# Smaller, earlier operand loads in the opening of an attention and two-MoE-layer kernel

**Trace summary.** The page is one execution under the profiler, slowest core; times in us unless marked ns, Lnnn a source line. Parts: engine busy times, 40 slices in busy tenths (PEclk is TensorE's granted clock), DMA queues, the critical chain, the costliest instruction groups (busy, mean ns, idle before and its releaser), DMA issues.

```text
span 715.6 us, 12902 instructions
## 1 busy us (share of the span) xinstructions
PE 708.2 (99%) x4718; PEld 678.1 (95%) x4718; DVE 477.4 (67%) x848; ACT 410.4 (57%) x842; POOL 391.2 (55%) x400
## 2 busy tenths in 40 slices
PE   8999999999999999999999999999999999999998
PEld 7879999999999998999999999999999999999998
DVE  5987777767777777746966554645555699754650
ACT  6997777677777776674634343344433487245340
POOL 3785554544455455885848976849566947300000
PEclk9999999999999999999999999999999999999999
DMA  8826654655555435224223423505226765896812
GB/s 321 293 104 220 218 210 177 201 197 207 194 177 189 177 133 179 84 95 154 89 104 107 168 95 107 184 30 185 85 101 243 266 231 193 319 324 207 278 67 89
DMA packets 57562, 125.25 MB, mean 175 GB/s; under 512 B 4768, under 2 KB 31136, under 8 KB 57504
## 3 DMA queue, kind: packets, MB, share of 16 engines
q1 hardware_dynamic: 55392, 121.33, 48.3%
q10 hardware_dynamic: 2112, 3.15, 1.3%
HBM read 75.04 MB, written 34.21 MB: 153 GB/s over the span
## 4 chain that ended last, share of the span: by engine, by line
PE 94%; DMA 3%; DVE 2%; ACT 0%; issue 0%; POOL 0%; SPq 0%; POOLq 0%
PE banks L693 37%; PE banks L854 18%; PE banks L679 15%; PE banks L644 12%; PE banks L630 4%; DMA early<-in_early 2%; PE banks L665 2%; PE banks L596 2%; PE banks L597 2%; PE banks L615 1%; PE banks L577 1%; DMA ln_bits<-solu 1%; PE banks L613 0%; DVE stats L1260 0%; PE banks L663 0%
## 5 line engine op out<-in xcount | busy, mean ns | idle before, releaser
L693 PE MATMUL banks<-xs_hi,w_hi 128*128 128x384 f32 x504 | 169.5, 336 | 0.0
L693 PE MATMUL banks<-xs_hi,w_lo 128*128 128x384 f32 x504 | 169.3, 336 | 0.0
L693 PE MATMUL banks<-xs_lo,w_hi 128*128 128x384 f32 x504 | 169.1, 336 | 0.0
L693 PEld LDWEIGHTS banks<-xs_hi,w_hi 128*128 128x128 f32 x504 | 94.7, 188 | 0.5 <-DVE xs_lo L1291 0.3
L693 PEld LDWEIGHTS banks<-xs_lo,w_hi 128*128 128x128 f32 x504 | 94.7, 188 | 0.0
L693 PEld LDWEIGHTS banks<-xs_hi,w_lo 128*128 128x128 f32 x504 | 94.7, 188 | 0.0
L679 PE MATMUL banks<-lnt_hi,wout_hi 128*128 128x256 f32 (+1 forms) x288 | 85.2, 296 | 0.0
L854 PE MATMUL banks<-lot_hi,wo_hi 128*128 128x384 f32 x252 | 84.7, 336 | 0.0
L854 PE MATMUL banks<-lot_hi,wo_lo 128*128 128x384 f32 x252 | 84.5, 335 | 0.0
L854 PE MATMUL banks<-lot_lo,wo_hi 128*128 128x384 f32 x252 | 84.4, 335 | 0.0
L872 ACT ACTIVATE g_sum<-banks 128x384 f32<-128x384 f32 x84 | 41.2, 490 | 74.6 <-PE banks L693 58.5
(11 more groups left out here) (116 smaller groups left out, 1723.4 us busy)
## 6 DMA issues: line engine op xcount, KB each, us to landing
lot_raw<-unit_scratch SPq DMA_DIRECT2D x63, 384.0 KB, 4.7
qk_raw<-in_qk SPq DMA_DIRECT2D x28, 768.0 KB, 4.1
unit_scratch<-st_sums SPq DMA_DIRECT2D x18, 576.0 KB, 4.8
ln_bits<-solu SPq DMA_DIRECT2D x30, 256.0 KB, 2.5
fold_bits<-fold SPq DMA_DIRECT2D x28, 256.0 KB, 2.3
unit_scratch<-st_even SPq DMA_DIRECT2D x18, 384.0 KB, 2.5
unit_scratch<-st_odd SPq DMA_DIRECT2D x18, 384.0 KB, 3.2
w_raw<-in_wb SPq DMA_DIRECT2D x12, 512.0 KB, 3.5
```

The source lines that it names most:

```text
L693: last = mm(ps[n % 2], w_of[l][:, k * P:(k + 1) * P], x_of[r][:, k * HALF:(k + 1) * HALF], start=start and k == 0 and i == 0, stop=k == 1 ...
```

**Timings so far.**

| | before |
|---|---|
| median time | 719.08 us |
| time of the profiled execution | 717.54 us |
| its span | 715.6 us |
| PE busy | 708.2 us (99%) |
| DVE, ACT, POOL busy | 477.4, 410.4, 391.2 us |
| share of PE in the chain that ended last | 94% |

**Computes.**

```python
# q, k, v: (4, 8, 576, 64); window 128, a slope for each head
scores = where(mask, q @ k.T / sqrt(64) + bias, -1e9)
attn = exp(scores - max(scores)); attn = attn / (sum(attn) + 1e-9)
x = (attn @ v) as (2304, 512)
h = x @ w_in                                   # w_in: 512 x 1024
solu = h * softmax(h)
ln = (solu - mean) / sqrt(var + 1e-6) * g_ln
x = ln @ w_out                                 # w_out: 1024 x 512
out = (silu(x @ w_gate) * (x @ w_val)) @ w_out2  # 512 x 1536, 1536 x 512
```

**Modification.** Operand tiles of the opening have 80 rows instead of 128 (the rows left out are zeros), so a load has 320 KB instead of 512. The mask is a load of its own, issued by ScalarE. Tile 2 gets an operand memory of its own, and its loads are issued further ahead; tile 3 then takes the part of tile 0. The two tiles that a score needs no longer lie side by side, so the scores of tiles 2 and 3 are made with 128 columns at a time; those of the first group of tile 2 go to spare banks. The scores of tile 2 stand ahead of `attend(0, 0)` and the product with `w_in` in TensorE's order. The fillers go from 17 to 7. The product with `w_in` waits for the high part of x first, for the low part only where it reads it. GpSimd's low part of a piece is made in four parts of 256 columns.

```diff
@@ -73,6 +73,7 @@
 E_Q = ((0, 1, 4, 5), (13, 14, 15, 16))
 E_K = ((2, 3, 6, 7), (9, 10, 11, 12))
 E_MASK, E_SLOTS = 8, 17
+E_ROWS = 80
 WRITTEN = 11
 POOL_GAINS = (5,)
 ACT_GAINS = tuple(n for n in range(CM, 8) if n not in POOL_GAINS)
@@ -86,7 +87,7 @@
         eng.wait_ge(semaphore, value)
 
 
-def layers_kernel(nc, first_d, early_d, qk_d, v_d, wa_d, wb_d, wo_d, const_d, out_d):
+def layers_kernel(nc, first_d, mask_d, early_d, qk_d, v_d, wa_d, wb_d, wo_d, const_d, out_d):
     x2_d = nc.dram_tensor("x2_scratch", (P, CM, TOK), F32, kind="Internal").ap()
     u_d = nc.dram_tensor("unit_scratch", (BLOCKS, 7, LOTS, P, 2, HALF), F32, kind="Internal").ap()
     with ExitStack() as ctx:
@@ -147,6 +148,7 @@
         fold_bits = at("fold_bits", SPARE, [P, 2, 4, P], F32R)
         unit = at("unit", SPARE + 4608, [P, P], F32R)
         early = [at(f"early{g}", W_AT0 + 4 * E_SLOTS * P * g, [P, E_SLOTS, P]) for g in range(2)]
+        early2 = [at(f"early2_{g}", OUT1 + 40960 + 4096 * g, [P, 8, P]) for g in range(2)]
         stage = at("stage", W_AT0 + 8 * E_SLOTS * P, [P, STAGES, PIECE])
 
 
@@ -190,9 +192,9 @@
             c, j = ORDER[n]
             return st_odd[PAIRS.index(n) % 2] if c % 2 else st_even[j]
 
-        const_in = sem("const_in")
+        const_in, mask_in = sem("const_in"), sem("mask_in")
         stage_in = [sem(f"stage_in{n}") for n in range(STAGES)]
-        early_in = [[sem(f"early_in{n}{g}") for g in range(2)] for n in range(2)]
+        early_in = [[sem(f"early_in{n}{g}") for g in range(2)] for n in range(EARLY)]
         qk_in = [sem(f"qk_in{n}") for n in range(2)]
         v_in = [sem(f"v_in{n}") for n in range(2)]
         x2_sent = [sem(f"x2_sent{n}") for n in range(2)]
@@ -252,8 +254,12 @@
 
         s_view, h_view = (x.rearrange("p a (b s k) -> p (a b) s k", b=2, s=2) for x in (scores, ps_h))
 
+        spare_view = banks[:, 4:6, :].rearrange("p a (b s k) -> p (a b) s k", b=2, s=2)
+
         def score_view(a, g):
 
+            if is_at(a, 2) and g == 0:
+                return spare_view
             return h_view if isinstance(a, int) and a < 2 and g else s_view
 
         Q, Q_POS = 1, 2
@@ -335,15 +341,15 @@
 
         @block.sync
         def _(sp):
-            def load_first(g, slots):
-                sp.dma_start(early[g][:, 0:slots, :].rearrange("p s k -> p (s k)"),
-                             first_d[g, :, 0:slots * P]).then_inc(early_in[0][g], 16)
+            def load_first(g):
+                sp.dma_start(early[g][0:E_ROWS, 0:E_MASK, :].rearrange("p s k -> p (s k)"),
+                             first_d[g]).then_inc(early_in[0][g], 16)
 
             def load_early(t, g):
-                n, into = t % 2, early[g]
-                wait(sp, scores_ready, 2 * (t - 1) + g + 1 if t > 1 else 0)
-                into = into[:, 0:E_MASK, :] if n == 0 else into[:, E_MASK + 1:E_SLOTS, :]
-                sp.dma_start(into.rearrange("p s k -> p (s k)"), early_d[t - 1, g]).then_inc(early_in[n][g], 16)
+                if t == 3:
+                    sp.wait_ge(scores_ready, 2 + g + 1)
+                into = (None, early[g][:, E_MASK + 1:E_SLOTS, :], early2[g], early[g][:, 0:E_MASK, :])[t]
+                sp.dma_start(into[0:E_ROWS].rearrange("p s k -> p (s k)"), early_d[t - 1, g]).then_inc(early_in[t][g], 16)
 
             def load_qk(t, g):
                 sp.wait_ge(qk_done, qk_units(t - 1, g))
@@ -387,27 +393,27 @@
                 return dram[t] if isinstance(t, int) else dram[ds(t, 1)].rearrange("a p n -> (a p) n")
 
             def opening():
-                load_first(0, E_MASK + 1)
-                load_first(1, E_MASK)
+                load_first(0)
+                load_first(1)
                 sp.dma_start(const[:, :], const_d).then_inc(const_in, 16)
                 load_early(1, 0)
                 load_early(1, 1)
                 load_piece(0)
+                load_early(2, 0)
+                load_v(0, 0)
                 load_piece(1)
-                load_v(0, 0)
+                load_early(2, 1)
                 load_piece(2)
-                load_early(2, 0)
                 load_piece(3)
+                load_early(3, 0)
+                load_early(3, 1)
                 load_piece(4)
-                load_early(2, 1)
                 load_piece(5)
                 for g in range(2):
                     load_last_k(g)
                 load_piece(6)
                 load_v(1, 1)
-                load_early(3, 0)
                 load_piece(7)
-                load_early(3, 1)
                 load_qk(4, 0)
                 load_v(2, 0)
                 load_qk(4, 1)
@@ -553,28 +559,39 @@
             def keep_warm(n):
 
                 for _ in range(n):
-                    mm(ps_x2[:, 0:P], solu[:, 0, 0:P], solu[:, 0, 0:P], start=True, stop=True)
+                    mm(ps_x[:, 0:P], solu[:, 0, 0:P], solu[:, 0, 0:P], start=True, stop=True)
+
+            rows = slice(0, E_ROWS)
 
             def first_scores(g):
 
                 pe.wait_ge(early_in[0][g], 16)
                 into = ps_h if g else scores
                 for i in range(4):
-                    last = mm(into[:, i // 2, i % 2 * 256:i % 2 * 256 + P], early[g][:, E_Q[0][i], :],
-                              early[g][:, E_K[0][i], :], start=True, stop=True)
+                    last = mm(into[:, i // 2, i % 2 * 256:i % 2 * 256 + P], early[g][rows, E_Q[0][i], :],
+                              early[g][rows, E_K[0][i], :], start=True, stop=True)
                 last.then_inc(scores_ready, 1)
 
             def early_scores(a, g):
 
                 u = 2 * a + g
-                pe.wait_ge(early_in[a % 2][g], 16 * (a // 2 + 1))
-                wait(pe, selected, u if u > 4 else u - 1)
-                into = ps_h if a < 2 and g else scores
+                pe.wait_ge(early_in[a][g], 16)
+                if a != 2 or g:
+                    pe.wait_ge(selected, u - 2 if a == 2 else u if a == 3 else u - 1)
+                into = ps_h if a < 2 and g else banks[:, 4:6, :] if a == 2 and g == 0 else scores
                 for i in range(4):
                     at = into[:, i // 2, i % 2 * 256:(i % 2 + 1) * 256]
-                    even, odd = E_K[0][i], E_K[1][i]
-                    keys = early[g][:, even:odd + 1:odd - even, :]
-                    last = mm(at, early[g][:, E_Q[a % 2][i], :], keys, start=True, stop=True)
+                    if a == 1:
+                        even, odd = E_K[0][i], E_K[1][i]
+                        keys = early[g][rows, even:odd + 1:odd - even, :]
+                        last = mm(at, early[g][rows, E_Q[1][i], :], keys, start=True, stop=True)
+                        continue
+                    other = early[g][rows, E_MASK + 1:E_SLOTS, :] if a == 2 else early[g][rows, 0:E_MASK, :]
+                    of_odd = [n - E_MASK - 1 for n in (E_Q[1][i], E_K[1][i])]
+                    queries = early2[g][rows, E_Q[0][i], :] if a == 2 else other[:, of_odd[0], :]
+                    for odd in range(2):
+                        keys = early2[g][rows, E_K[0][i], :] if odd == 0 else other[:, of_odd[1], :]
+                        last = mm(at[:, odd * P:(odd + 1) * P], queries, keys, start=True, stop=True)
                 last.then_inc(scores_ready, 1)
 
             def qk_scores(a, g):
@@ -635,12 +652,14 @@
             def hidden(t, n, odd, chunks=range(CM)):
 
                 if n == 0 and chunks[0] == 0:
-                    pe.wait_ge(x_done, t + 1)
+                    pe.wait_ge(x_hi, t + 1)
                     wait(pe, solu_done, t)
                 for c in chunks:
                     if is_at(t, 0) and n == 0:
                         pe.wait_ge(*win_lo(c))
                     for k, (l, r) in enumerate(PASSES):
+                        if n == 0 and c == 0 and k == 2:
+                            pe.wait_ge(x_done, t + 1)
                         last = mm(ps_h[:, n, :], xt[l][:, c, :], win[r][:, c, n * 512:(n + 1) * 512],
                                   start=c == 0 and k == 0, stop=c == CM - 1 and k == 2)
                 if chunks[-1] == CM - 1:
@@ -775,25 +794,24 @@
 
             def opening():
                 pe.wait_ge(warm_set, 1)
-                keep_warm(7)
+                keep_warm(5)
                 first_scores(0)
                 first_scores(1)
-                keep_warm(6)
+                keep_warm(2)
                 early_scores(1, 0)
+                early_scores(1, 1)
                 pe.wait_ge(const_in, 16)
                 transpose_probs(0, 0)
-                early_scores(1, 1)
+                early_scores(2, 0)
                 transpose_probs(0, 1)
-                keep_warm(4)
                 attend(0, 0)
-                early_scores(2, 0)
+                early_scores(2, 1)
                 pe.wait_ge(selected, 4)
                 hidden(0, 0, 0, range(0, 1))
                 transpose_probs(1, 0)
                 hidden(0, 0, 0, range(1, CM))
                 hidden(0, 1, 0)
                 transpose_probs(1, 1)
```

(17 more changed lines are left out.)

**Forecast.** The prediction took the opening's waits as the limit, priced by ScalarE's idle time: 0.7, 0.44 and 1.16 us make 2.3 us; with a few tenths for extra matmuls, it took 2.2 off 719.08, giving 716.9 us, range 714.8 to 719.2.

**After the run.** Slower: a run takes 0.96% more time than it did.

The change made the kernel slower: 724.69 us (median of 5 runs, 723.78 to 727.38) against 717.67 us for the kernel before (5 runs, 717.43 to 719.75). The ratio is 1.0096, with a 95% interval of 1.0082 to 1.0111. The 719.08 us from which the forecast counts are the median of three of the five runs of the kernel before. In what follows one execution is left out, of the changed kernel with 17 fillers, which took 794.15 us at a granted clock of 0.82.

What follows compares the result with a forecast made beforehand.

Steps and rivals of the forecast that it cites:

- 0.7 us for smaller first loads: Opening: first loads cut from 576 KB to 320 KB bring the first scores, and ScalarE, about 0.7 us forward.
- ScalarE's 0.44 and 1.16 us: Opening: ScalarE's waits for a piece of w_in (0.44 us) and the third tile's second scores (1.16 us) go.
- a rival with one chance in ten: Opening: fewer fillers keep TensorE slow through first and second scores; some 3 us lost, about 720.0 us; slower 0.10.
- the time of GpSimd's cut subtraction: Opening: subtraction cut in four may shrink VectorE's 1.42 us small add; it overlaps the rest, no gain counted.
- Tiles of 80 rows cut each load by 0.5 us at 393 GB/s: Opening, queues full: operand loads fall from 512 KB to 320 KB, 0.5 us each at 393 GB/s.
- The 17 us wait for the third tile's operands goes: Opening: with own memory the third tile's load goes out at about 4 us; the 17.07 us wait goes, not paying in full.
- Twice as many matmuls, of half the columns, cost a few tenths: Scores of the third and fourth tiles: twice as many matmuls of half the columns cost a few tenths.

**Why the prediction was wrong.**

Forecast was 716.9 us, a gain of 2.2 us on 719.08, with one chance in ten for slower. Measured was a loss of 0.96%, 7 us on 717.67.

**The step that failed.** The sum added up waits that would go (0.7 us for smaller first loads, ScalarE's 0.44 and 1.16 us) and put two things at nothing that the change also touches: TensorE's rate in the opening, left to a rival with one chance in ten, and the time of GpSimd's cut subtraction, which was said to overlap the rest. Each of the two is a limit that costs nearly the whole loss when it alone is left.

**The main cause.** TensorE ran the opening at the lower of its two levels until about 24 us. The scores of the second tile, 16 matmuls of 256 columns, took 7.19 us where the kernel before took 3.9 us for them, what followed up to 24 us took nearly twice its time too, and the product with w_in began at 26.05 us instead of 18.80. What keeps the level down is two parts of the change together: matmuls that use 80 of 128 rows, and 7 fillers instead of 17. In the kernel before, 80 rows alone gave a ratio of 1.0012 and 7 fillers alone 1.0004; both together gave 1.0048, with the full rate at 19.6 us instead of 9.3 with the 7 fillers alone. Part of the rest can be read in the chain of waits, though no run isolates it: both sets of the third tile's scores now stand ahead of the product (3.4 and 2.3 us, most of it at the low rate), where only one did before, at 2.0 us.

**A second limit of the same size lay behind the first.** With 128 rows in loads and matmuls, TensorE was at its full rate from 9.3 us, and the kernel still lost 0.84%: now TensorE waited 4.8 us for GpSimd, whose subtraction in parts of 256 columns took 6.52 us instead of 4.7 and pushed back the scaling of probabilities behind it. With the subtraction whole as well, the ratio fell to 1.0022. With the subtraction whole but 80 rows and 7 fillers kept, it stayed at 1.0095. Undoing the 80 rows or the cut subtraction alone does almost nothing, undoing both wins back 0.74%. The ten fillers put back, with 80 rows and the cut subtraction kept, won back 0.53% (ratio 1.0043); its only trace is of its longest execution, so how is not shown.

Point by point:

- "Tiles of 80 rows cut each load by 0.5 us at 393 GB/s." Failed, and with it the 0.7 us for an earlier start. The queues were as busy but moved 234 and 253 GB/s in the windows from 5 to 15 us; the first two loads landed 3.7 and 4.8 us after their issue (before 3.5 and 4.4), the first scores began at 4.47 us (before 4.29), ScalarE's work on them at 8.21 (before 7.66). A load of 80 rows takes the queues about as long as one of 128. This fits a rule of the Trainium skill (SBUF — State Buffer, "Door 1: The DMA port swizzle"): DMA bandwidth depends on how many of the 16 ports the partitions reach, and partitions 0 to 63 reach only eight. No run here shows the ports themselves.
- "The 17 us wait for the third tile's operands goes." Right, and of no use: TensorE came to these scores at 17.54 us, so busy was it with slow matmuls. At the full rate, in three runs with 128 rows, it came to them at 12.8 to 14.4 us without a wait, and the product with w_in still began no earlier than before (18.86 to 19.22 us against 18.80): both sets of the third tile's scores lay ahead of it.
- "ScalarE's idle time prices the gain, 0.44 and 1.16 us." The two waits went, but new ones came: 3.35 and 2.72 us for the first transposes, which the slow TensorE brought late, and 1.57 us for the first piece of w_in. (The last is not in the trace of the same loads with the subtraction whole.) A wait that goes is a gain only if nothing new stands ahead of that engine.
- "Twice as many matmuls, of half the columns, cost a few tenths." At the full rate they cost less: 16 of them took 1.79 us (from 36.98 us), where eight of 256 columns took 1.73 us in the kernel before.
- "GpSimd's cut subtraction may shorten VectorE's small add; it overlaps the rest." The add did shrink, from 1.42 to 0.44 us. Left out was the price on GpSimd. A part of 256 columns took 0.72 us, more than a quarter of the 2.37 us of a whole one, so two pieces took 5.52 us in the change instead of 4.68. In the run with 128 rows one part took 1.71 us besides, as VectorE's own subtraction had begun just ahead of it, which made it 6.52. The Trainium skill (SBUF — State Buffer, "SBUF: two separate sides") says that of a GpSimd instruction and a VectorE one that needs the port pair which the two engines share, whichever starts first holds the pair for its whole instruction. The trace agrees, with this part, and with the add at 1.46 us beside a whole subtraction and 0.39 beside one in parts.
- "Slower if fewer fillers leave TensorE at its slow pace, some 3 us for first and second scores, 720.0 us." This was the right way to the other side, mis-sized and held too unlikely. The two sets of scores alone took 4.5 us longer (3.79 and 7.19 us instead of 2.60 and 3.9), and the slow pace lasted until 24 us, over two transposes, the third tile's first scores and the attention product as well. And fewer fillers alone did not cause it.

What stays open: the last 0.22%, with 128 rows and the whole subtraction. The old order of the first transposes doesn't change it (1.0022 again), though TensorE's wait for GpSimd fell from 1.0 to 0.4 us with it: its wait for a load of v grew from 0.7 to 1.6 us. The kernel before has no such wait; no run tests it. How much of the step from 1.0095 to 1.0022 belongs to the loads of 80 rows, and how much to TensorE's rate, wasn't separated; in the kernel before, whose loads have 128 rows, scores of 80 rows and 7 fillers cost 0.48% by the rate alone. Nor are 80 rows quite harmless with 17 fillers: five of ten such executions of the kernel before took 719.89 to 721.38 us, the others 717.44 to 718.88, and no long one has a trace.

**What to carry to other kernels.**

When a change takes away both filler work and part of what each matmul uses, ask what TensorE's rate will be in that stretch before pricing any wait; read it from the matmul durations, since the granted clock of the profile may stand at 1.00 all the while, as it did here up to 24 us. Test such parts in pairs as well as alone: here two edits cost 0.12% and 0.04% alone and 0.48% together, and two limits side by side hid each other, so that undoing either one seemed to prove it harmless. Look at the spread of the executions as well as at their median. And a load with fewer partitions isn't a shorter load until a trace shows its landing time.

**What the runs showed of the hardware.**

- In the changed kernel TensorE was busy from 9.70 to 24 us without a gap and by its durations stayed at the lower level (0.45 us a matmul of 256 columns), with matmuls of 80 rows for most of it. With 128 rows in the same order the full rate came at about 9.3 us (0.23 us a matmul). The Trainium skill (TensorE: Matmul & The Clock Gate, "What's actually happening") says that activity releases the throttle; here 14 us of it, most of it matmuls of 80 rows, went by at the lower level.
- When the full rate comes is not fixed: with 17 fillers and scores of 80 rows it came within the first scores, by 7 us, in one trace, and at about 12.2 us in another kernel that does the same work up to there.
- A stop of 3.42 us dropped TensorE to the lower level again, for about 2.7 us (with 128 rows, from 23.58 us; the granted clock was 0.80 from 20 to 25 us).
- In the stretch from 5 to 10 us, with loads of 320 KB to 80 partitions in it, the queues moved 234 GB/s at a DMA share of 1.00 (277 at 1.03 in another run of the same loads); with loads of 512 KB to 128 partitions 420 GB/s at 1.04.
- GpSimd's subtraction of two pieces took 4.68 us whole, 5.52 us in eight parts, and 6.52 us in eight parts when a subtraction of VectorE had begun just ahead of one of them.
